# Signals raised early and one weight split moved at the hand-over from the experts to the last network

**Profiler page.** The page is one execution under the profiler, slowest core; times in us unless marked ns, Lnnn a source line. Parts: engine busy times, 40 slices in busy tenths (PEclk is TensorE's granted clock), DMA queues, the critical chain, the costliest instruction groups (busy, mean ns, idle before and its releaser), DMA issues.

```text
span 955.5 us, 17295 instructions
## 1 busy us (share of the span) xinstructions
PE 891.5 (93%) x5783; PEld 757.4 (79%) x5783; DVE 585.3 (61%) x929; ACT 485.4 (51%) x842; POOL 149.0 (16%) x162
## 2 busy tenths in 40 slices
PE   4999999999999519999999999999995999999998
PEld 4876676776766319998999989998894999999997
DVE  4687777767777576766767666576666423323322
ACT  4676767677766325746557565574656111111111
POOL 2222232222221011102011020110102111011000
PEclk9999999999999759999999999999998999999999
DMA  5112112111100057977869778796784121021000
GB/s 114 26 29 64 42 25 62 25 45 41 41 25 17 17 196 256 374 234 248 284 222 297 230 248 279 231 304 212 245 328 153 35 66 44 22 66 44 22 23 23
DMA packets 119661, 125.62 MB, mean 131 GB/s; under 512 B 45520, under 2 KB 90704, under 8 KB 119632
## 3 DMA queue, kind: packets, MB, share of 16 engines
q1 hardware_dynamic: 112944, 102.69, 34.3%
q0 software_dynamic: 6688, 22.55, 7.2%
HBM read 110.80 MB, written 14.42 MB: 131 GB/s over the span
## 4 chain that ended last, share of the span: by engine, by line
PE 82%; DVE 10%; issue 4%; ACT 3%; DMA 1%; SPq 0%; POOL 0%; DVEq 0%; ACTq 0%; POOLq 0%
PE ps L834 19%; PE ps L836 19%; PE ps L835 19%; PE ps L751 6%; PE ps L781 4%; PE ps L741 3%; PE ps L706 3%; PE ps L717 2%; PE ps L743 2%; DVE negmax L1317 2%; PE ps L827 2%; PE ps L703 1%; DVE q_hl L1260 1%; DVE ffn_w_lo L1484 1%; ACT k_top L1014 1%
## 5 line engine op out<-in xcount | busy, mean ns | idle before, releaser
L1465 DVE TENSOR_TENSOR w_lo<-raw,w_hi 128x1024 fp32r<-128x1024 f32 x152 | 182.7, 1224 | 71.5 <-ACT w_hi L1095 70.9
L1095 ACT CAST w_hi<-raw 128x1024 fp32r<-128x1024 f32 x152 | 156.2, 1052 | 49.7 <-PE ps L836 49.7
L834 PE MATMUL ps<-xT_hi,ffn_w_hi 128*128 128x256 f32 x432 | 123.0, 285 | 3.5 <-DVEq L1596 3.5
L835 PE MATMUL ps<-xT_lo,ffn_w_hi 128*128 128x256 f32 x432 | 122.9, 285 | 0.0
L836 PE MATMUL ps<-xT_hi,ffn_w_lo 128*128 128x256 f32 x432 | 122.9, 284 | 0.0
L834 PE MATMUL ps<-xT_hi,w_hi 128*128 128x256 f32 x384 | 109.6, 285 | 2.4 <-DVE xT_lo L1473 1.9
L1317 DVE TENSOR_REDUCE negmax<-ps 128x1 f32<-128x768 f32 x96 | 91.7, 955 | 32.4 <-PE ps L743 31.9
L835 PE MATMUL ps<-xT_lo,w_hi 128*128 128x256 f32 x384 | 109.3, 285 | 0.0
L836 PE MATMUL ps<-xT_hi,w_lo 128*128 128x256 f32 x384 | 109.3, 285 | 0.0
L834 PE MATMUL ps<-w_hi,hT_hi 128*128 128x512 f32 x248 | 98.3, 396 | 0.0
L836 PE MATMUL ps<-w_hi,hT_lo 128*128 128x512 f32 x248 | 96.7, 390 | 0.0
(11 more groups left out here) (196 smaller groups left out, 1652.9 us busy)
## 6 DMA issues: line engine op xcount, KB each, us to landing
raw<-in_moe_w SPq DMA_DIRECT2D x152, 512.0 KB, 4.3
expert_out<-y_sb POOLq DMA_DIRECT2D x12, 512.0 KB, 3.6
f_raw<-in_ffn_w SPq DMA_DIRECT2D x3, 1536.0 KB, 14.0
qk<-in_q SPq DMA_DIRECT2D x16, 192.0 KB, 2.8
qk<-in_k SPq DMA_DIRECT2D x16, 192.0 KB, 3.2
vals<-in_v SPq DMA_DIRECT2D x16, 192.0 KB, 3.3
x<-x_pair SPq DMA_DIRECT2D x8, 384.0 KB, 3.0
out<-y_sb SPq DMA_DIRECT2D x6, 512.0 KB, 2.8
```

Source lines behind the costliest of these rows:

```text
L834: pe.matmul(dst, a_hi, b_hi, start=first, stop=False)
L835: pe.matmul(dst, a_hi, b_lo, start=False, stop=False)
L1095: act.copy(w_part(0, c), raw[:, c, :]).then_inc(s_split_a, 1)
L1465: dve.tensor_tensor(w_part(1, c), raw[:, c, :], w_part(0, c).bitcast(F32), ALU.subtract).then_inc(s_split_d, 1)
```

**Old kernel.**

| what | before |
|---|---|
| time, median of 3 runs | 954.8 us (954.67 to 956.81) |
| the profiled execution's own time | 957.29 us |
| its span | 955.5 us |
| PE busy | 891.5 us, 93% |
| DVE busy | 585.3 us, 61% |
| ACT busy | 485.4 us, 51% |
| chain of waits, whole span | PE 82%, DVE 10%, issue 4%, ACT 3%, DMA 1% |
| mean granted TensorE clock | 0.975 |

**Computes.**

```python
for e in range(E):
    for k in range(2):
        mask = top2[:, k] == e
        h = np.maximum(x[mask] @ w1[e], 0.0)
        out[mask] += top2_w[mask, k, None] * (h @ w2[e])
...
h = np.maximum(np.maximum(x @ w1, x @ w2), x @ w3)     # 1536x512 @ 512x768
return (h @ w_out).astype(np.float32)                  # 1536x768 @ 768x512
```

**Change tried.** The counts 1 and 2 of `s_fmx` and 1 of `s_fyd` are raised by VectorE ahead of the expert stage, and no longer behind the low parts of the last weights. The second half of the split of weight 1 is moved: on ScalarE from ahead of the copy of the last result (in `second_layer`) to behind it, on VectorE from ahead of `combine_first` to behind it. TensorE turns the marks of the last tile ahead of the second half of `h_rows`.

```diff
@@ TensorE, small()
                 turn_next(after, loaded)
-                turn_h(i, h, 1)
                 if not after:
                     pe.wait_ge(s_lhot, 2)
                     for t in range(2):
                         mm = pe.transpose(xp_bank(0)[:, t * P:(t + 1) * P], last_hot[:, t, :], ident)
                     mm.then_inc(s_lsp, 1)
+                turn_h(i, h, 1)
                 second_layer(k, 1, lambda c: h + c // 2 + 1 + 2)
@@ ScalarE, small()
                     act.wait_ge(s_split_d, 8 * TILES + 8)
-                    for i in (0, 1):
-                        ffn_high(i, 0)
-                        ffn_high(i, 1)
+                    ffn_high(0, 0)
+                    ffn_high(0, 1)
+                    ffn_high(1, 0)
@@ ScalarE, behind the expert stage
             small(UNITS, 3 * UNITS, 10 * UNITS, 0)
+            ffn_high(1, 1)
             ffn_high(2, 0)
             ffn_high(2, 1)
@@ VectorE, ahead of the expert stage
             dve.sem_inc(s_yd, 1)
+            dve.sem_inc(s_fmx, 2)
+            dve.sem_inc(s_fyd, 1)
@@ VectorE, small()
                 if last:
-                    for i in (0, 1):
-                        ffn_low(i, 0)
-                        ffn_low(i, 1)
+                    ffn_low(0, 0)
+                    ffn_low(0, 1)
+                    ffn_low(1, 0)
@@ VectorE, behind the expert stage
             combine_first()
+            ffn_low(1, 1)
             combined_low(0)
             for i in (2, 3):
                 ffn_low(i, 0)
                 ffn_low(i, 1)
-            dve.sem_inc(s_fmx, 2)
-            dve.sem_inc(s_fyd, 1)
```

**After the run.** New time over old: 0.9954, so close to no change.

The changed kernel took 951.57 us (median of 9 runs, 950.61 to 953.98), the kernel before 956.69 us (median of 9 runs that include its first three, 953.72 to 958.12). The ratio is 0.9954, interval 0.9942 to 0.9967: 4.4 us faster (3.2 to 5.5), 0.46%.

What follows compares the result with a forecast made beforehand. The prediction took TensorE to bound the kernel from 740.41 us on, so an earlier first matmul of the last network counts in full: 2.19 + 1.69 = 3.9 us. Predicted 950.9 us, range 949.2 to 952.2.

Steps and rivals of the forecast that it cites:

- the term of the signals: Before the last network's first matmul: raising VectorE's late signal long before removes TensorE's wait from 738.22 to 740.41, 2.19 us.
- The moved split: On VectorE: one of four low parts moves behind the combination into a 1.82 us gap; low rows come 1.69 us earlier.
- The inputs of the combination: At VectorE's combination: the product of the picked rows, ended at 730.83 before, comes earlier still and is wanted near 731.8.
- The prediction's way to a slower kernel: ScalarE's high parts of the last weights come late, their load sharing the DMA; a 7 us stall would give 958 us.
- The slow start of the network: The first 3.6 us of the last network run at granted clock 0.53, expected again after the change.
- The shorter pauses may bring the rise forward or leave out part of the slow stretch: At the clock's rise near the last network's start: an estimated 1.5 us more gain at most.

**Why the prediction was right in part, and where it missed.**

The prediction held the change to be worth what it takes off the start of the first matmul of the last network: 2.19 us by signals raised early and 1.69 us by half a weight's split moved, 3.9 us in all, to be taken from 954.8 us. The step that failed is the term of the signals, which measured 1.73 us and not 2.19, and beside it the 954.8 us themselves, which lay 1.9 us below the median of nine runs. A third step, that the slow matmuls at the start move along with it, held with both parts in place but not for either part alone. Times "behind the copy" are counted from VectorE's copy of the second-to-last result of the experts, an event just ahead of the hand-over that every kernel has.

**The main cause.** The kernel is faster because the first matmul of the last network starts earlier, 22.35 us behind the copy and no longer 25.79: 3.44 us. Two waits in a row were shortened, and each was shown alone. With only the signals raised early the first matmul started 1.73 us earlier; with only half a weight's split moved behind the combination it started 1.67 us earlier; the sum is 3.40. Turning the marks earlier, alone, moved it by 0.02 us. All of this arrived at the end only because the end of the stretch that TensorE spends at half clock also came 3.6 us earlier. With either part alone it stayed within 0.3 us of where it was, and of 1.73 and 1.67 us at the start 0.89 and 1.07 arrived. In the profile the whole is worth 3.55 us at the end, and the timing says 4.4 (3.2 to 5.5).

**The early signal, forecast at 2.19 us, measured 1.73: the mechanism right, the size wrong.** TensorE waits first for the low parts of the turned rows (the low rows), then for the signal. The prediction took the time between the end of the low rows (738.22) and the first matmul (740.41) as all gained. 0.45 us of it stay: low rows done at 733.37, first matmul at 733.82. Behind the wait for the low rows TensorE has four more waits to go through; while the late signal ended last they were hidden for the most part, and now they are in the path. With the waits for the rows put last the gap was 0.14 us. So the term is 1.74 us. The trace doesn't show the sequencer's own work; the experiment does. The Trainium skill (Perfetto Trace Analysis, "Identifying Dependency Chains") says that an instruction which waits on several engines may have extra event instructions with the other conditions put ahead of it. The 0.3 us that the new order took off fit this, though no row here shows such instructions.

The prediction also has it that the late signal was raised only behind the low parts of the last weights. That is its place in VectorE's program, but not its time: the low parts were done at 744.89, and TensorE started at 740.41, 0.16 us behind the end of ScalarE's last high part. With the split alone moved, it was 0.17 us. So the wait that the early signals removed was one for ScalarE. The sum doesn't change by this, since it took the end of the wait from the trace.

**The moved split, forecast at 1.69 us: right.** Alone it moved the first matmul by 1.67 us. In the changed kernel the combination of the rows, their turn and the low rows came 1.68, 1.68 and 1.70 us earlier, and the low part moved behind the combination (729.94 to 731.69) ended 0.13 us before the first low rows started, as forecast (0.1).

**The inputs of the combination: right.** The product of the picked rows, which the combination needs, ended at 726.90 in the kernel after and was wanted at 728.62. The prediction's way to a slower kernel, a stall on late high parts of the last weights, didn't come: they were cast at once behind the high parts of the rows, 732.54 to 735.39.

**The slow start of the network, "I expect this again": it came, but not for the reason that the sum took for granted.** The prediction expected the first 3.6 us of the network at a granted clock of 0.53 again, so its sum lets the slow matmuls move with the start. With either part alone they did not. The clock rose 29.3 us (signals alone) and 28.9 us (split alone) behind the copy, as in the kernel before (29.2), so the matmuls won at the front ran at half speed, and of 1.73 and 1.67 us there arrived 0.89 and 1.07 us at the end. With both parts the whole slow stretch was 6.9 us long and not 10.2, the rise came 3.6 us earlier, at 25.5, and nothing was lost. The prediction named this as a chance, "The shorter pauses may bring the rise forward or leave out part of the slow stretch", and held it for gain on top. It was no gain on top: without it, by the same reckoning as for the halves, half of the 3.44 us would have gone, and inside the network 3.2 us were still slow, where 3.4 had been. This isn't the chance of one execution: of 19 runs of the two kernels with both parts, 18 have a mean clock of 0.977, and the one of the changed kernel at 0.975 was its slowest, 953.98 us. The 25 runs of the kernel before timed beside the two halves have 0.973 or 0.975. Of the 20 runs of the halves, one took 3040.07 us at 1.000, for a reason not known; of the other 19 one had 0.977, and it was the fastest, 952.41 us. By the timing the halves gave 1.1 (0.2 to 2.2) and 0.8 us (-0.4 to 1.9), the whole 4.4 (3.2 to 5.5). Those intervals are wide, and the kernel timed beside the halves with both parts and TensorE's waits reordered gave 3.5 (2.4 to 4.6); so that the whole is more than the sum rests on the profiles and the mean clocks more than on the timing.

That the clock does this was shown by filling the pauses of TensorE with products that nobody uses: the clock stayed at 1.00, the kernel before ended 2.40 us earlier, and on top of that the early signals brought 1.43 us at the end of a start 1.60 us earlier, where with the pauses unfilled they had brought 0.89 of 1.73. The Trainium skill (TensorE: Matmul & The Clock Gate, "What's actually happening") has it that the throttled state is the default and that activity releases it. The runs agree: in the kernel before the clock fell from 1.00 to 0.50 when TensorE had been idle for 2.7 us, and with the pauses filled it did not fall.

**The time.** Forecast were 3.9 us less than 954.8, so 950.9, with 949.2 to 952.2 around it. The measured ratio says 4.4 us; without the 0.45 us of the four waits the forecast would have been 3.4, which the interval holds too. What put the time out of place was to stand on 954.8: over 9 runs the kernel before had a median of 956.69 and runs from 953.72 to 958.12. By that median the ratio gives 956.69 x 0.9954 = 952.3 us, just past the upper bound; the changed kernel's own median was 951.57. The range was about the mechanism and left this spread out.

**What stays open.** Whether the total of the pauses or the length of one of them decides if the slow stretch is 10.2 or 6.9 us long wasn't tried, so why both parts together shortened it and neither did alone is open. Nor is it known where the differences ahead of the change come from, such as the 3.15 us between the two profiled executions.

**What to carry to other kernels.**

Count both traces from a common event just ahead of the change: the raw spans here differed by 6.7 us, and only 3.55 of them were the change's. When the wait that ends last is taken away, look at what the sequencer still has to go through behind the next one, and put the wait that will end last at the end of the row. And where TensorE starts again at half its clock, an earlier start is worth its full length only if the rise moves with it: look at when the clock rises, not only at when the first matmul starts.

**What the runs showed of the hardware that was not expected.**

- Going through four further waits cost TensorE 0.3 us between the end of the last producer and the first matmul (0.44 against 0.14 us), and the 0.46 us were there at full clock as well.
- The slow stretch at this hand-over was 10.2 to 10.3 us long in four kernels with different pauses (before, signals alone, split alone, marks alone) and 6.8 to 6.9 us in the two with both parts. It didn't follow the start of the matmuls in between: slow time inside the network was 3.4, 5.3, 4.8, 4.3, 3.2 and 4.0 us.
- Two small gains of about 1 us each at the end (0.89 and 1.07) became 3.55 us in one kernel, in which the slow stretch was also 3.4 us shorter.
- A signal that stood behind VectorE's low parts in its program was seen by TensorE 4.5 us before those low parts were done (740.41 against 744.89), 0.16 us behind the end of the ScalarE cast that the last of them waits for.
